# Three reorderings inside the step loop of a chunked attention kernel: a load on the SyncE queue, a copy on ScalarE, a copy on VectorE

**Profile.** How to read it: one execution, slowest core, us unless ns; L and a number is a source line. 1 busy time by engine, 2 the same in 40 slices (tenths; PEclk the granted TensorE clock), 3 DMA queues, 4 the chain that set the end, 5 groups by cost and what they waited for, 6 DMA issues and landing times.

```text
span 846.2 us, 27172 instructions
## 1 busy us (share of the span) xinstructions
PE 774.5 (92%) x11941; PEld 718.6 (85%) x11941; DVE 533.0 (63%) x802; ACT 395.8 (47%) x545; POOL 298.7 (35%) x548
## 2 busy tenths in 40 slices
PE   4778797899999978888899999999999999999998
PEld 4677786788888866777788999999999999999998
DVE  5985675587777844334468379534795247853485
ACT  2223343335344524545556177621777128671285
POOL 5288883780871888830012200212002020030200
PEclk9977998899999979889999999999999999999999
DMA  8995994968886574355160010100101001100001
GB/s 112 146 141 93 125 125 85 126 91 150 99 118 124 97 148 83 91 121 106 37 199 1 1 38 19 48 1 1 38 20 47 1 1 38 41 26 1 1 1 46
DMA packets 239056, 58.92 MB, mean 70 GB/s; under 512 B 229312, under 2 KB 234332, under 8 KB 238940
## 3 DMA queue, kind: packets, MB, share of 16 engines
q1 hardware_dynamic: 167292, 44.73, 28.2%
q10 hardware_dynamic: 71648, 12.46, 10.7%
HBM read 43.01 MB, written 14.16 MB: 68 GB/s over the span
## 4 chain that ended last, share of the span: by engine, by line
PE 69%; POOL 10%; issue 5%; ACTq 4%; DVE 4%; DMA 3%; ACT 3%; SPq 2%; DVEq 0%; POOLq 0%
PE p L1110 42%; PE p L751 9%; PE p L849 3%; POOL t_half L490 3%; POOL prod L487 3%; PE p L1202 3%; PE p L859 2%; POOL t_pair L490 2%; POOL t_half L487 2%; PE p L921 2%; PE p L836 2%; ACTq L596 2%; PE p L886 2%; PE p L817 2%; PE p L905 1%
## 5 line engine op out<-in xcount | busy, mean ns | idle before, releaser
L1425 POOL TENSOR_TENSOR big<-stage,big 128x1024 fp32r<-128x1024 f32 x12 | 28.8, 2398 | 257.5 <-DVE stage L1365 257.5
L1110 PE MATMUL p<-xs,w 128*128 128x384 f32 x560 | 110.1, 335 | 0.0
L1110 PE MATMUL p<-wsg_hi,big 128*128 128x384 f32 x384 | 98.6, 335 | 2.0 <-ACT stage L1264 1.7
L1110 PEld LDWEIGHTS p<-xs,w 128*128 128x128 f32 x560 | 98.5, 188 | 0.3
L487 POOL TENSOR_TENSOR t_half<-t_pair 128x30 f32<-128x30 f32 (+14 forms) x120 | 69.4, 578 | 67.3 <-DMA t_pair<-m_more 38.9
L1110 PE MATMUL p<-wo,big 128*128 128x320 f32 x576 | 87.3, 309 | 0.0
L1110 PEld LDWEIGHTS p<-wo,big 128*128 128x128 f32 x576 | 85.3, 188 | 1.2 <-issue 1.2
L524 ACT ACTIVATE x_sb<-p 32x320 f32<-32x320 f32 x48 | 20.5, 427 | 120.1 <-PE p L817 107.2
L490 POOL TENSOR_TENSOR t_pair<-t_pair,t_half 128x30 f32<-128x30 f32 (+14 forms) x120 | 69.4, 578 | 9.4
L1110 PEld LDWEIGHTS p<-wsg_hi,big 128*128 128x128 f32 x384 | 69.6, 188 | 2.9 <-ACT stage L1264 2.3
L921 PE MATMUL p<-a_t,kb_t 40*128 40x64 f32 x768 | 51.7, 283 | 9.8 <-issue 7.7
(11 more groups left out here) (158 smaller groups left out, 1709.2 us busy)
## 6 DMA issues: line engine op xcount, KB each, us to landing
vp<-in_v_dram ACTq DMA_DIRECT2D x96, 40.0 KB, 2.5
raw_r<-in_r_dram SPq DMA_DIRECT2D x48, 80.0 KB, 3.5
x_scratch<-y_t ACTq DMA_DIRECT2D x48, 80.0 KB
out_dram<-stage SPq DMA_DIRECT2D x11, 320.0 KB, 2.4
stage<-in_moe_w_sg_dram SPq DMA_DIRECT2D x1, 2304.0 KB, 10.7
tmp<-x_scratch SPq DMA_DIRECT2D x3, 768.0 KB, 4.5
raw_b<-in_b_dram SPq DMA_DIRECT2D x24, 80.0 KB
stage<-in_b_dram SPq DMA_DIRECT2D x20, 80.0 KB
```

The costliest lines, as they stand in the source:

```text
L1110: last = pe.matmul(out_of(p, half), l, r, start=step == 0 and first, stop=step == steps - 1 and not part)
L1425: pool.tensor_tensor(dst, src, hi.bitcast(F32), ALU.subtract).then_inc(sem_, 1)
```

**Starting point.**

| | us |
|---|---|
| median of 3 runs | 848.25 |
| profiled execution: its own time / its span | 848.25 / 846.2 |
| busy PE / DVE / ACT / POOL over the span | 774.5 / 533.0 / 395.8 / 298.7 |
| 150 to 370 us (attention): PE busy of 220 | 194.9 |
| same stretch, DVE / ACT / POOL busy | 143.3 / 95.0 / 153.3 |
| 430 to 846 us (gated layers): PE busy of 416 | 410.6 |
| one a_t scaling on DVE (L660) | 0.68 |
| one kb_n copy on ACT (L568) / the two r_t copies (L576) | 0.70 / 1.20 |

**Computes.**

```python
def _attn_ref(r, k, v, w, a, b):            # each (4, 8, 768, 40)
    state = np.zeros((B, H, D, D)); y = np.zeros_like(r)
    for t in range(S):
        kt, vt, rt = k[:, :, t], v[:, :, t], r[:, :, t]
        wt, at, bt = w[:, :, t], a[:, :, t], b[:, :, t]
        y[:, :, t] = np.einsum('bhd,bhde->bhe', rt, state)
        Sa = np.einsum('bhde,bhe->bhd', state, at)
        state = state * wt[:, :, None, :] - np.einsum('bhd,bhe->bhde', Sa, bt)
        state = state + np.einsum('bhd,bhe->bhde', vt, kt)
    return y

x = attn_out.transpose(0, 2, 1, 3).reshape(4, 768, 320)
# layer 1: h = gelu(x @ w_in); u, v = halves of h; v = layernorm(v) * g_ln
#          v = w_sg over the sequence @ v + b_sg;  x = x + (u * v) @ w_out
# layer 2: h = relu(x @ w_in); out = (h * sigmoid(conv3(h))) @ w_out
```

**Patch.** Three blocks are moved inside the body of a step; nothing is added or removed. On SyncE the wait for r_full and the load of the next raw_r go from the head of the step to behind the n_t stores, the loads of w, b, a of the early steps and the load of a set (t_pair). On ScalarE the copy of kb_n goes behind the two copies of r_t. On VectorE the copy of half of x_sb goes behind the scaling of kb_t and a_t.

```diff
@@ SyncE
             for s in range(NC + LAG + 2):
-                ur = unit(s - 1 - R_LAG)
-                if ur is not None and ur + 1 < NU:
-                    sp.wait_ge(r_full, ur + 1)
-                    load_r(ur + 1)
                 u = unit(s - 1)
                 if u is not None:
                     g, at = set_of(u)
                     sp.wait_ge(n_done, 2 * u + 2)
...
                     if u == 3:
                         load_r(0)
+                ur = unit(s - 1 - R_LAG)
+                if ur is not None and ur + 1 < NU:
+                    sp.wait_ge(r_full, ur + 1)
+                    load_r(ur + 1)
                 for g in range(SETS):
@@ ScalarE
-                if u is not None:
-                    act.wait_ge(kbn_full, u + 1)
-                    if u >= RK:
-                        act.wait_ge(y_full, last_use(u - RK) + 1)
-                    act.activation(kb_n[:, u % RK], free(p3[:], 0, [[P, 8], [HP, 2], [1, D]]), ACT.Copy).then_inc(kbn_out, 1)
                 ur = unit(s - R_LAG)
                 if ur is not None:
                     act.wait_ge(r_full, ur + 1)
...
                                        p1[rows, 1].rearrange("p (n t) -> p n t", t=P), ACT.Copy).then_inc(r_out, 1)
+                if u is not None:
+                    act.wait_ge(kbn_full, u + 1)
+                    if u >= RK:
+                        act.wait_ge(y_full, last_use(u - RK) + 1)
+                    act.activation(kb_n[:, u % RK], free(p3[:], 0, [[P, 8], [HP, 2], [1, D]]), ACT.Copy).then_inc(kbn_out, 1)
@@ VectorE
-                if c is not None:
-                    dve.wait_ge(x_full, c + 1)
-                    for h2 in range(2):
-                        dve.tensor_copy(own(x_sb[:], 1, h2), own(x_psum, 1, h2)).then_inc(x_moved, 1)
                 if u is not None:
...
                                              op1=ALU.mult).then_inc(a_scaled, 1)
+                if c is not None:
+                    dve.wait_ge(x_full, c + 1)
+                    for h2 in range(2):
+                        dve.tensor_copy(own(x_sb[:], 1, h2), own(x_psum, 1, h2)).then_inc(x_moved, 1)
```

**Estimate beforehand.** TensorE was taken as the limit in steps 8 to 24, at 13.6 to 15 us a step. Delays of 42 + 5 = 47 us, less about a quarter, gave 848 + 34 = 882 us, range 862 to 900.

**After the run.** New time over old: 1.0236, so slower.

The changed kernel takes 869.33 us (median of 4 runs, 867.41 to 870.89); the kernel before took 849.08 us beside it. The ratio is 1.0236, with a 95% interval of 1.0208 to 1.0266: about 20 us slower.

A forecast was written before the change was run, and what follows sets the result against it.

The forecast's parts named there:

- The main cause, as forecast: SyncE, steps 8 to 24: raw_r's load behind the n_t stores makes TensorE wait, 19 + 23 = 42 us.
- The six steps that load a set: SyncE: raw_r, also behind t_pair, lands at 272.0 while TensorE transposes at 268.08; some 3.9 us each, 23 us.
- The plain steps: SyncE, about eleven steps without a set: raw_r behind the stores lands at 269.8; TensorE waits some 1.7 us each, 19 us.
- hides inside the wait for r: VectorE: the later x_sb copy starts the t_sb matmuls 1 us later, in parallel with raw_r's lateness; priced at nothing.
- nobody waits for what VectorE gets earlier: VectorE: kb_t and a_t, now scaled before the x_sb copy, come earlier without any gain.
- The kb_n copy on ScalarE: ScalarE: 1.20 us of r_t copies now precede it; transposes of vp wait, 0.3 us a step, 5 us in all.
- The sum: Steps 8 to 24: 42 us for raw_r plus 5 us for kb_n, 47 us before absorption.
- the quarter taken off: Taken off the 47 us, about that share: steps already waiting elsewhere absorb part, some stores issue 1 to 2 us earlier; leaves 34 us.

**Why the prediction was right, and where its sizes were off.**

The forecast was 882 us, 34 us slower, with a range of 862 to 900 us. The kernel takes 869.33 us, 20 us slower: inside the range, on the forecast side, with the size too large.

**The main cause, as forecast: the load of raw_r now comes behind the n_t stores and, in six steps, behind the load of a set.** With that load moved alone the kernel took 868.03 us, 1.92% more than the kernel before; with it put back and all else as in the change, only 0.64% more was left of the 2.36%. TensorE waits 20.3 us for raw_r in the trace of the changed kernel, against 4.3 us before. The time with that load moved alone lies inside the range too, so the direction doesn't rest on luck; some of the sizes below do.

**The six steps that load a set: the total right.** The prediction gave them 3.9 us each, 23 us in all. They wait between 2.0 and 4.9 us, 20.0 us in all, in the changed kernel and 23.9 us with the load moved alone. Three things stand in line there: SyncE's queue waits 1.2 us until the stores have landed, t_pair's issue takes 0.34 us, and raw_r then lands 4.8 us after its issue (median of the two loads, step 20), against 3.2 us as the median over all steps and the 3.5 us of the forecast. Two errors offset each other in step 20: raw_r was issued 1.7 us before TensorE was free for it (274.07 against 275.80), where the forecast had 0.9 us, and was there 5.8 us after the first issue (279.90), where the forecast had 4.8 us.

The long landing goes with what stands ahead in the queue, t_pair with 512 KB in this step. In the steps with a set the median of the two loads is 3.6 to 5.0 us, in the plain steps 9 to 23 it is 2.6 to 3.7 us. The kernel before shows the like elsewhere: there the load at the head of a step came seven times right behind twelve loads of k, b and a, and landed after 5.0 to 5.5 us in five of the seven (2.8 and 3.7 us in the other two), in all five early enough not to be waited for. The Trainium skill ("DMA: Bandwidth & Descriptors", section "Queues, rings and completion order") says that each DMA engine consumes the descriptors of one queue's ring in order; the 4.8 us is in line with that.

Issuing raw_r ahead of the set, with everything else of the change kept, brought the kernel from 1.0236 to 1.0122 of the time before: that order alone is about half of the whole loss. How the half divides between the wait for the stores and t_pair's own transfer was not measured.

**The plain steps: the term that was mis-sized.** The prediction gave eleven of them 1.7 us each, 19 us. In the changed kernel they wait 0.3 us for raw_r altogether. Three things differ from the sum in the traces. The price came from one step in which the four stores took 2.58 us to issue and from a landing of 3.5 us; in the plain steps of the changed kernel the stores mostly took 1.8 to 2.6 us and the landing 2.6 to 3.7 us. The second load of the pair was put 1.3 us behind the first, and comes 0.65 us behind it in step 20 and in at least seven of the eleven plain steps. And the late x_sb copy puts TensorE's need for raw_r off by about 1 us. How much each of these hides was not tested one by one, but without the copy's move the lateness does show: with the load moved alone six plain steps wait 6.4 us in all. With the load alone, and ahead of the set, the kernel was still 0.91% slower, so standing behind four stores does cost by itself, some 8 us; inside the whole change what it adds to the two copies, 1.22% against 0.64%, is not clear of the intervals.

**The x_sb copy on VectorE: "hides inside the wait for r" held only where there is such a wait.** It was priced at nothing. In the plain steps nothing waits for raw_r, so the copy sets the delay there: the wait ahead of the t_sb matmuls grew from 13.8 to 26.7 us in the traces (1.5 us of it lies in the waits for t_sb itself, 4.8 against 3.3 us). Moved alone it cost 0.48% (0.18 to 0.77), about 4 us. That nobody waits for what VectorE gets earlier, kb_t and a_t, is not shown by itself; no net gain showed, since the kernel with only this moved was slower (856.33 us beside 851.53 us).

**The kb_n copy on ScalarE: the mechanism right, its price not confirmed by the time.** The forecast was 0.3 us a step, 5 us. The trace of the changed kernel shows 4.0 us in eleven waits of at most 0.4 us; alone the move measured 0.18% (-0.15 to 0.52), which can't be told from nothing.

**The sum was too high, and the quarter taken off too little.** The sum of 47 us was 42 us for raw_r, 5 us for kb_n and nothing for x_sb; in the traces these three waits grew by 16.0 + 4.0 + 12.9 = 32.9 us. That it isn't further off is luck: the 26 us too many for raw_r were partly made up by the 13 us for x_sb that the sum left out. Of the 32.9 us, 20.1 us arrived as idle time of TensorE, so more than a third was absorbed and not a quarter. Its other waits shrank by the rest; the largest is the one ahead of the products for the next n_t, which had 7.7 us of gaps in the trace before and 1.2 us after. That a wait early in a step takes the place of a later one, because the other engines catch up meanwhile, would explain it; it was not tested by itself.

The prediction also put a step at 13.6 to 15 us, with few gaps. In the kernel before that holds for ten of the 17 steps from 8 to 24; the others take 16 to 21 us and the mean is 15.6 us. Whether the delays were absorbed in the long steps is not shown.

**What to carry to other kernels.**

In a queue that issues in order, look at what a moved load will stand behind: the issue time of the stores ahead of it, any wait for a landing that one of them carries, and the bytes of a large transfer just issued. When a buffer is single and its load can start a whole step early, keep it ahead of the work that becomes ready only at the step's end. When a change moves several things, price each step type by itself: two delays hide in each other only in the steps in which both exist.

**What the runs showed of the hardware.**

Two 80 KB loads landed 4.4 and 5.2 us (median 4.8) after their issue when a 512 KB load had been issued 0.4 and 1.0 us ahead of them in the same queue, against a median of 3.2 us over all loads of their kind in that kernel. In the kernel before, without a set ahead, such pairs landed after 5.0 to 5.5 us (medians) in five of the seven steps in which they stood right behind twelve other 80 KB loads of the same queue, and after 2.8 and 3.7 us in the other two. Between the end of the last store's issue and the issue that waits for the stores to land the queue stood still for 1.2 us in each of the six steps of the changed kernel that load a set (in step 20, 273.69 - 272.48). Grown waits on TensorE overstate what a move costs: with only the x_sb copy moved, the waits ahead of the t_sb matmuls grew by 9.1 us (22.9 against 13.8) and the time by about 4 us.
